# A three-stage kernel in which token numbers are sent four heads earlier, loop bounds and first stores change place, and the last output tile is stored in thirds

## The chip, the cores and the metric

The kernel runs on one core of a Trainium2 chip. Its time is device microseconds of that core; the smaller the better. The engines are PE (TensorE, matrix products; PEld is its weight load), DVE (VectorE), ACT (ScalarE), POOL (GpSimd) and SP (SyncE, which here only waits and issues DMAs). A "q" behind an engine's name (ACTq) is its sequencer: register, wait and DMA-issuing instructions. All share one on-chip memory, PE writes its sums into eight banks of its own, and order between engines is kept by semaphores alone.

## The reference

```python
scores = scale * q @ k^T ; masked by blocks of 64 ; attn = softmax(scores)
x = (attn @ v)                      # 4 batches x 8 heads x 576 tokens x 64 -> 2304 tokens x 512
logits = x @ w_gate ; noisy = logits + log1p(exp(x @ w_noise)) * noise
top2 of 8 experts per token, their weights = softmax over the two
x = sum over the two of weight * (relu(x @ w1[e]) @ w2[e])     # w1: 512 x 1024, w2: 1024 x 512
h = x @ w_in ; out = (h * clip(h + 3, 0, 6) / 6) @ w_out       # w_in: 512 x 2048, w_out: 2048 x 512
```

## The kernel before

**Precision.** Every product of the experts and of the last stage is made of three: each operand is split into a high part (an ACT copy, suffix `h`) and a low part (a DVE subtraction, suffix `l`), and PE adds high*high, high*low and low*high in one bank (`three`, L1528 to L1530). So each operand tile goes bank, ACT copy, DVE subtraction, PE.

**Attention.** PE runs through 32 heads. In the turn of head h it makes the row maxima of head h + 2, the scores of head h + 1 and the outputs of head h. ACT makes the high parts of q and k four heads ahead (`high_q`, L846, `high_k`, L851), puts the maxima into a row of the query tile (`max_row`, L857) and takes exponentials. POOL makes the low parts of q and k of each head (`low_parts`, L694 and L701), and behind heads 6, 9, ... 27 splits one unit of the first expert's weights (`split`, L680 and L684). SP loads q and k of a pair of heads (`load_qk`, L463 and L465), but only once POOL has made the low parts of the pair that used the buffer: for the pair of heads 30 and 31 that is the low part of head 27.

**Routing.** After the last head of a batch its logits are whole, and DVE does the routing of that batch in nine steps (`step`), laid between the row maxima of later heads by the table `STEP_AT`. For the first two batches DVE ends with an address for each of a batch's ten columns of (choice, tile of 128 tokens), and POOL sends the token numbers there by indirect DMAs, two per head from head `SEND_AT[b]` on (`send`, L734); behind each pair of sends it waits until both have landed. SP then reads the whole table back into `tab` (L562). The third batch is put into the table by one-hot products on PE (`table`, L1595) at head 30, the fourth after the first products of the expert stage. DVE adds table and product (`first_rows`, L1249), and with that the first 384 tokens of expert 0 are known: POOL gathers them (`gather`, L750) into `xg`.

**Experts.** The first expert has a tile of 384 tokens (`first_head`) and further ones of 256 (`more_part`), each other expert tiles of 640 (`expert_tile`). PE transposes gathered rows (L1692), multiplies with `w1` (`up`, into banks 5 to 7 in turn), and a step behind with `w2` (`down`, into banks 0 to 4). The results go over `ybuf` to `y_slots` in main memory (`y_store`, L927, issued by ACT). How many tiles an expert has is known only on the chip: each engine reads loop bounds into registers (`head_bounds`, L413 to L415, and `tile_bounds`, L428 and L429), as TENSOR_LOAD with two register instructions behind it.

**Last stage.** POOL gathers each token's two result rows (L810), DVE or POOL adds them, PE transposes (L1811), and six tiles of 384 tokens go through `w_in` and `w_out`. The output of a tile, 768 KB, is stored by one DMA of SP (L621).

## Time and profile before

| | |
|---|---|
| time, median of 3 runs | 1162.27 us (1161.24 to 1163.65) |
| the profiled execution | 1163.27 us, its span 1161.5 us |
| PE busy | 1123.1 us, 97% of the span |
| DVE, ACT, POOL busy | 43%, 35%, 22% |
| chain that ended last | PE 86%, POOL 4%, issue 3%, DVE 2%, ACTq 2% |
| stages (from the timeline) | attention to 244.6 us, first head of expert 0 to 293.7, its second part to 324.9, seven experts to 738.6, last stage to 1156.4 |

The time of an execution is its span and some 1.8 us around it. PE is the bound in every stage, so only time in which PE stands still or runs at the lower of its two clocks (1.2 and 2.4 GHz, in the profile 0.50 and 1.00) can be won.

### The profile page before, as it was taken

What the parts mean: (1) busy time and instruction counts of PE and PEld (TensorE: products, weight loads), DVE (VectorE), ACT (ScalarE), POOL (GpSimd) and SP (SyncE); (2) the same over time, 40 slices, a digit from 0 to 9 for tenths busy, and PEclk for the clock granted to TensorE, in tenths of its full rate; (3) what the DMA queues carried; (4) which work ended last, traced back from release to release, by engine and by line L of the source; (5) the groups of instructions that cost most, each with busy time, mean ns of one, the idle gap of its engine ahead of it and who ended that gap; (6) DMA issues with size and microseconds to landing.
All of it is one profiled execution on the core that took longest, in us unless ns stands there. A gap on an engine that the chain in (4) does not pass through costs nothing.

```text
span 1161.5 us, 18287 instructions
## 1 busy us (share of the span) xinstructions
PE 1123.1 (97%) x6632; PEld 1031.8 (89%) x6633; DVE 498.5 (43%) x1039; ACT 409.5 (35%) x763; POOL 253.9 (22%) x325
## 2 busy tenths in 40 slices
PE   5999999979899999999999999899999999999998
PEld 5999999979789888989998989799999999999997
DVE  6556566748234343333333333444333333333222
ACT  5555555424133232333333323333222222222222
POOL 8566576621020000000000002601000100100000
PEclk9999999989899999999999999899999999999999
DMA  8898877433454343434343434621011110100000
GB/s 191 214 226 192 186 171 160 92 124 118 112 190 164 118 163 119 163 117 152 127 149 121 155 119 154 197 65 37 33 31 46 37 42 22 36 27 0 28 1 28
DMA packets 88669, 128.61 MB, mean 111 GB/s; under 512 B 33500, under 2 KB 42972, under 8 KB 88608
## 3 DMA queue, kind: packets, MB, share of 16 engines
q1 hardware_dynamic: 75824, 95.54, 29.0%
q0 software_dynamic: 7280, 21.77, 6.4%
q10 hardware_dynamic: 5504, 10.49, 2.7%
q8 instruction: 38, 0.62, 0.2%
q14 instruction: 23, 0.19, 0.1%
HBM read 87.52 MB, written 31.06 MB: 102 GB/s over the span
## 4 chain that ended last, share of the span: by engine, by line
PE 86%; POOL 4%; issue 3%; DVE 2%; ACTq 2%; ACT 1%; DMA 1%; SPq 0%; POOLq 0%; DVEq 0%
PE bank L1528 24%; PE bank L1530 24%; PE bank L1529 24%; PE bank L1646 6%; PE bank L1562 2%; PE bank L1692 2%; PE bank L1628 2%; PE bank L1627 2%; POOL token_at L734 2%; PE bank L1575 1%; POOL k_hl L701 1%; POOL q_lh L694 1%; PE bank L1607 1%; PE bank L1811 1%; ACTq L429 1%
## 5 line engine op out<-in xcount | busy, mean ns | idle before, releaser
L1499 DVE SCALAR_TENSOR_TENSOR gg<-tt,bank 128x384 f32<-128x384 f32 x96 | 53.2, 554 | 202.2 <-ACT tt L1039 202.2
L1646 PE MATMUL bank<-v_aug,ex 128*128 128x128 f32 x960 | 129.3, 277 | 0.0
L1039 ACT ACTIVATE tt<-bank 128x384 f32<-128x384 f32 x96 | 47.2, 492 | 232.5 <-PE bank L1530 232.5
L1646 PEld LDWEIGHTS bank<-v_aug,ex 128*128 128x128 f32 x960 | 121.8, 192 | 2.4
L1106 DVE TENSOR_REDUCE negmax<-bank 128x1 fp32r<-128x576 f32 (+4 forms) x160 | 83.5, 540 | 83.3 <-PE bank L1562 79.3
L750 POOL DMA_INDIRECT xg<-x_rows,idx x37 | 36.2, 979 | 322.5 <-DVE xtl L1369 313.9
L867 ACT ACTIVATE ex<-bank 128x448 f32<-128x448 f32 (+2 forms) x128 | 61.0, 503 | 83.6 <-PE bank L1628 83.6
L1375 DVE SCALAR_TENSOR_TENSOR ht0l<-bank,ht0h 128x384 fp32r<-128x384 f32 (+1 forms) x64 | 31.4, 491 | 130.0 <-ACT ht0h L912 129.9
L912 ACT ACTIVATE ht0h<-bank 128x384 fp32r<-128x384 f32 (+1 forms) x64 | 28.0, 438 | 158.7 <-PE bank L1530 136.0
L1528 PE MATMUL bank<-xth,wa 128*128 128x384 f32 (+1 forms) x256 | 81.0, 316 | 2.6 <-DVE xtl L1369 1.5
L1530 PE MATMUL bank<-xth,wa 128*128 128x384 f32 (+1 forms) x256 | 80.6, 315 | 0.0
L1529 PE MATMUL bank<-xtl,wa 128*128 128x384 f32 (+1 forms) x256 | 80.4, 314 | 0.0
L1375 DVE SCALAR_TENSOR_TENSOR ht1l<-bank,ht1h 128x384 fp32r<-128x384 f32 (+1 forms) x64 | 31.4, 491 | 113.2 <-ACT ht1h L912 113.1
L1528 PE MATMUL bank<-xth,wb 128*128 128x384 f32 (+1 forms) x256 | 79.4, 310 | 0.1
L1530 PE MATMUL bank<-xth,wb 128*128 128x384 f32 (+1 forms) x256 | 79.3, 310 | 0.0
L1529 PE MATMUL bank<-xtl,wb 128*128 128x384 f32 (+1 forms) x256 | 79.1, 309 | 0.0
L912 ACT ACTIVATE ht1h<-bank 128x384 fp32r<-128x384 f32 (+1 forms) x64 | 28.0, 438 | 136.4 <-PE bank L1530 136.4
L810 POOL DMA_INDIRECT ga<-y_slots,route_tok x18 | 17.7, 982 | 254.9 <-PE bank L1811 234.9
L1562 PE MATMUL bank<-k_aux,q_aux 96*128 96x288 f32 (+2 forms) x192 | 60.1, 369 | 12.9 <-DVE k_aux L1066 7.4
L1528 PE MATMUL bank<-x2t0h,wa 128*128 128x384 f32 x192 | 66.7, 347 | 3.1 <-DVE x2t0l L1481 3.1
L1530 PE MATMUL bank<-x2t0h,wa 128*128 128x384 f32 x192 | 65.8, 343 | 0.0
L1529 PE MATMUL bank<-x2t0l,wa 128*128 128x384 f32 x192 | 65.6, 341 | 0.0
(227 smaller groups left out, 2925.5 us busy)
## 6 DMA issues: line engine op xcount, KB each, us to landing
stage<-in_moe_w SPq DMA_DIRECT2D x64, 512.0 KB, 3.8
y_slots<-ga SPq DMA_DIRECT2D x42, 256.0 KB, 3.7
k_raw<-in_k_t SPq DMA_DIRECT2D x30, 288.0 KB, 5.1
y_slots<-ybuf ACTq DMA_DIRECT2D x16, 512.0 KB, 3.6
v_tr<-in_v_t SPq DMA_DIRECT2D x16, 288.0 KB, 5.1
out<-obuf SPq DMA_DIRECT2D x6, 768.0 KB, 3.5
q_raw<-in_q_t SPq DMA_DIRECT2D x15, 288.0 KB, 4.1
k_aux<-k_hl SPq DMA_DIRECT2D x30, 144.0 KB, 2.8
```

The source lines that it names most:

```text
L750: g.indirect_dma_start(out=xg[:, j, :], out_offset=None, in_=x_rows[0:known, :], in_offset=bass.IndirectOffsetOnAxis(ap=cols, axis=0),).th ...
L867: a.activation(ex[h % 2][:, lo:hi], st_view(h, n, lo, hi), ACT.Exp, scale=SCALE).then_inc(exp_done, 1)
L912: a.activation(ht[f % 2][0][:, 0:cols], bank[:, at_bank, 0:cols], ACT.Relu).then_inc(h_hi, 1)
L1039: a.activation(tt[:], bank[:, 3 + f % 4, 0:T2], ACT.Relu, bias=0.5, scale=1.0 / 6.0).then_inc(relu_ready, 1)
L1106: d.reduce_max(negmax[h % 2][:, at[0], at[1]:at[1] + 1], max_view(t), AX.X, negate=True).then_inc(max_done, 1)
L1375: d.scalar_tensor_tensor(out=at[1], in0=bank[:, at_bank, 0:cols], scalar=0.0, in1=at[0].bitcast(F32), op0=ALU.max, op1=ALU.subtract).then_ ...
L1499: d.scalar_tensor_tensor(out=gg[f % 2][:], in0=tt[:], scalar=1.0, in1=bank[:, 3 + f % 4, 0:T2], op0=ALU.min, op1=ALU.mult).then_inc(g_read ...
L1528: t_.matmul(dst, ah, bh, start=start, stop=False)
L1529: t_.matmul(dst, ah, bl, start=False, stop=False)
L1530: return t_.matmul(dst, al, bh, start=False, stop=stop)
L1562: last = t_.matmul(view[:, c0:c1], q_aux[0:MROW, r, t * P:(t + 1) * P], k_aux[0:MROW, r, c0:c1], start=True, stop=True)
L1646: last = t_.matmul(bank[:, O_BANK + i, t * ON:t * ON + WN], ex[h % 2][:, at:at + P], v_all[pair % 2][:, v_at:v_at + WN], start=c == 0, sto ...
```

## The change

- **Sends.** `STEP_AT` is rewritten: the routing of the first batch ends at head 16 and not 19, that of the second at head 22 and not 27, and `SEND_AT` goes from heads 24 and 29 to 20 and 25. All ten pairs of sends now stand between low parts; before, seven did, and three pairs came behind the last head.
- **First head.** The first tile's products of `up` use banks 7, 5, 6 in turn, and the first of them (`first_up`) does the eight products that need only the high parts before it waits for the low parts.
- **Bounds.** ACT and DVE read `head_bounds` in the middle of `first_head`, behind two of its five last transposes; ACT also reads the tile numbers of experts 1 and 2 there, and later reads one number per expert (`first_tile`), inside the tile before. Its loop over experts is written out. DVE reads its last bounds behind the first `x2` units.
- **First stores.** The two stores of `first_head` are issued by SP and not ACT; `weights` of DVE comes behind the second part of expert 0, and the zero tile is made by POOL in another buffer. SP sends the route table only before the last expert's loads.
- **Last stage.** `first_in` does the high parts' products first; the last tile's output is stored in thirds, the third by ACT.

```diff
@@ tables
-        STEP_AT = [[H * b + 11 + n for n in range(9)] for b in range(B - 2)] + [[27] * 3 + [28] * 3 + [29] * 2]
+        STEP_AT = [[11, 12, 12, 13, 13, 14, 15, 16, 16], [19] * 3 + [20] * 3 + [21] * 2 + [22],
+                   [27] * 3 + [28] * 3 + [29] * 2]
-        SEND_AT = [STEP_AT[0][8] + 5, STEP_AT[0][8] + 5 + NT]
+        SEND_AT = [20, 20 + NT]
+        HEAD_AT = [5 + (f + 2) % 3 for f in range(FC)]
-        TAIL_BANKS = [5 + (FC + n) % 3 for n in range(SUB)]
+        TAIL_BANKS = [5 + (FC + n + 2) % 3 for n in range(SUB)]
@@ SP
+            sp.wait_ge(y_act, 1)
+            sp.wait_ge(y_dve, 1)
+            store_head(0, 0, 2)
+            sp.wait_ge(y_act, 2)
+            store_head(2 * P, 2, 3)
+            zero_tile(0)
+            with sp.Fori(1, E - 1) as e:
+                load_expert(e, False, 1)
             sp.wait_ge(route_ready, 1)
...
-            zero_tile(0)
-            with sp.Fori(1, E - 1) as e:
-                load_expert(e, False, 1)
-            total = load_expert(E - 1, True, E - 1)
+            total = load_expert(E - 1, True, E - 1)
+            sp.wait_ge(route_stored, 16 * (B + 1))
...
+            for j, (done, n) in enumerate(((o2_act, 2 * NT2 - 1), (o2_dve, NT2))):
+                sp.wait_ge(done, n)
+                sp.dma_start(out_v[:, (NT2 - 1) * S2 + j, :], obuf[:, j, :]).then_inc(out_stored, 16)
@@ POOL, behind the gathers of the first head's last two tiles
+            g.memset(zeros[:], 0.0).then_inc(zeros_ready, 1)
@@ ACT, first_head
                 for n, j in enumerate(TAIL_TURNS):
                     t_unit_hi(LEAD + FC + n, TAIL_BANKS[n], j)
+                    if n == SUB - LEAD - 1:
+                        act.wait_ge(slots_ready, 1)
+                        bounds = head_bounds(act), [first_tile(act, e) for e in (1, 2)]
...
-                act.wait_ge(y_act, 1)
-                act.wait_ge(y_dve, 1)
-                y_store(0, 0, 0, 2)
-                act.wait_ge(y_act, 2)
-                y_store(2 * P, 0, 2, 3)
@@ ACT, expert_tile, and the loop over experts
+                        if part == 1 and f == 6 and e + 2 <= E:
+                            after = first_tile(act, e + 2)
-                lo, hi = tile_bounds(act, e, least)
-            _, total = tile_bounds(act, E - 1)
@@ DVE, first_head
+                    if n == SUB - LEAD - 1:
+                        dve.wait_ge(slots_ready, 1)
+                        bounds = head_bounds(dve)
-                weights()
                 y_out(2, 1)
-                dve.wait_ge(route_ready, 1)
-                d.memset(zeros[:], 0.0).then_inc(zeros_ready, 1)
...
                 more_part(k)
+            weights()
@@ PE
+            def first_up():
+                dst = bank[:, HEAD_AT[0], 0:HEAD]
+                pe.wait_ge(h_hi, LEAD)
+                for c in range(DC):
+                    for n, w in enumerate(w1_at(0, c, 0)):
+                        t_.matmul(dst, w, xt[0][:, c, 0:HEAD], start=c == n == 0, stop=False)
+                pe.wait_ge(h_lo, LEAD)
+                for c in range(DC):
+                    last = t_.matmul(dst, w1_at(0, c, 0)[0], xt[1][:, c, 0:HEAD], start=False, stop=c == DC - 1)
+                last.then_inc(h_ready, 1)
```

On POOL, from the low parts of head 20 on (`L694` and `L701` before are `L715` and `L722` after). Before:

```order
L701 TENSOR_TENSOR k_hl<-k_raw,k_hl 64x288 x2
L694 TENSOR_TENSOR q_lh<-q_raw,q_aux 64x288 x2
L701 TENSOR_TENSOR k_hl<-k_raw,k_hl 64x288 x2
L680 CAST wa<-stage 128x1024
L684 TENSOR_TENSOR wa<-stage,wa 128x256 x4
L694 TENSOR_TENSOR q_lh<-q_raw,q_aux 64x288 x2
L701 TENSOR_TENSOR k_hl<-k_raw,k_hl 64x288 x2
```

After:

```order
L722 TENSOR_TENSOR k_hl<-k_raw,k_hl 64x288 x2
L755 DMA token_at<-token_id,address 20480x1 x2
L715 TENSOR_TENSOR q_lh<-q_raw,q_aux 64x288 x2
L722 TENSOR_TENSOR k_hl<-k_raw,k_hl 64x288 x2
L701 CAST wa<-stage 128x1024
L705 TENSOR_TENSOR wa<-stage,wa 128x256 x4
L755 DMA token_at<-token_id,address 20480x1 x2
L715 TENSOR_TENSOR q_lh<-q_raw,q_aux 64x288 x2
L722 TENSOR_TENSOR k_hl<-k_raw,k_hl 64x288 x2
```

A pair of sends now stands behind the low parts of each of the heads 20 to 29. On ACT, the end of `first_head`, from its five copies of transposed rows on. Before:

```order
L908 ACTIVATE xth<-bank 128x4x128 x5
L922 ACTIVATE ybuf<-bank 128x512 x2
L927 DMA y_slots<-ybuf 128x2x512
L927 DMA y_slots<-ybuf 128x512
L413 TENSOR_LOAD head_parts
L413 ISA x2
L414 TENSOR_LOAD head_parts
```

After:

```order
L931 ACTIVATE xth<-bank 128x4x128 x2
L415 TENSOR_LOAD head_parts
L415 ISA x2
L416 TENSOR_LOAD head_parts
L416 ISA x2
L417 TENSOR_LOAD head_parts
L417 ISA x2
L436 TENSOR_LOAD tile
L436 ISA x2
L436 TENSOR_LOAD tile
L436 ISA x2
```

Behind these stand the other three copies and the two of `ybuf`; the two DMAs are gone from ACT.

## Rows read from the trace of the kernel before

**Rows 1.** Waits of PE: who waited for whom, us in total, times, longest.

```profile
PE bank L1528 <- DVE ht0l L1375: 7.7, 6, 5.4
```

**Rows 2.** Windows: length, busy (instructions) of PE, PEld, DVE, ACT, POOL, clock, DMA.

```profile
254.17:259.11 4.94, 4.94 (x15) 4.94 (x16) 2.85 (x15) 0.49 (x1) 0.00 (x0) 0.50 0.82 322
263.20:265.31 2.11, 2.11 (x14) 2.11 (x13) 2.08 (x10) 0.00 (x0) 0.00 (x0) 1.00 0.01 4
300.14:306.97 6.83, 4.86 (x16) 4.28 (x17) 0.76 (x2) 0.66 (x2) 0.00 (x0) 0.50 0.58 159
743.88:750.70 6.82, 5.99 (x19) 6.00 (x20) 2.30 (x4) 1.57 (x4) 5.29 (x6) 0.50 0.68 223
```

**Rows 3.** Timeline of PE, attention's end: start, length, instruction, idle before.

```profile
239.97 4.65 PE L1646 MATMUL bank<-v_aug,ex 128*128 128x128 f32 x40
248.24 0.66 PE L1692 MATMUL bank<-ident,xg 128*128 128x128 f32 x4 [3.62 <-DMA xg<-x_rows,idx_all]
...
254.17 0.66 PE L1528 MATMUL bank<-xth,wa 128*128 128x384 f32 x1 [1.51 <-DVE xtl L1369]
```

**Rows 4.** Timelines of PE, DVE and POOL, from table product to first gather.

```profile
236.78 1.29 PE L1595 MATMUL bank<-row_tok,col_hot 128*128 128x160 f32 x10
...
243.72 0.16 DVE L1249 TENSOR_TENSOR idx_all<-tab,bank 128x3 int32<-128x3 f32 x1 [7.61 <-DMA tab<-token_at]
...
244.70 0.99 POOL L750 DMA_INDIRECT xg<-x_rows,idx_all  x1 [4.00 <-DMA x_rows<-xo]
```

**Rows 5.** Chain that ended last (start, length, what), the third gather.

```profile
247.25 4.26 DMA xg<-x_rows,idx_all
```

**Rows 6.** Timeline of POOL in attention.

```profile
137.64 1.56 POOL L701 TENSOR_TENSOR k_hl<-k_raw,k_hl 64x288 fp32r<-64x288 f32 x2 [0.53 <-ACT k_hl L851]
...
181.69 0.96 POOL L734 DMA_INDIRECT token_at<-token_id,address  x1 [0.30 <-issue]
...
193.60 1.55 POOL L694 TENSOR_TENSOR q_lh<-q_raw,q_aux 64x288 fp32r<-64x288 f32 x2 [1.26 <-DMA token_at<-token_id,address]
195.22 1.56 POOL L701 TENSOR_TENSOR k_hl<-k_raw,k_hl 64x288 fp32r<-64x288 f32 x2
...
198.00 2.79 POOL L684 TENSOR_TENSOR wa<-stage,wa 128x256 fp32r<-128x256 f32 x4
```

**Rows 7.** Waits of POOL for landed sends: total, times, longest.

```profile
POOL q_lh L694 <- DMA token_at<-token_id,address: 16.1, 7, 4.0
```

**Rows 8.** Timelines of SP, ACT and PE: loads for heads 30 and 31.

```profile
197.50 1.30 SPq L465 DMA_DIRECT2D k_raw<-in_k_t  x2
...
205.60 0.67 ACT L846 ACTIVATE q_aux<-q_raw 64x576 fp32r<-64x576 f32 x1
...
208.30 0.42 PE L1627 MATMUL bank<-q_lh,k_hl 128*128 128x384 f32 x1
```

**Rows 9.** DMA issues of the page: count, KB each, us to landing.

```profile
k_raw<-in_k_t SPq DMA_DIRECT2D x30, 288.0 KB, 5.1
...
out<-obuf SPq DMA_DIRECT2D x6, 768.0 KB, 3.5
```

**Rows 10.** Timeline of ACT at the end of the first head.

```profile
290.96 1.58 ACT L908 ACTIVATE xth<-bank 128x512 fp32r<-128x512 f32 x3 [1.87 <-PE bank L1692]
```

**Rows 11.** Chain that ended last, from there to the second part.

```profile
297.82 1.58 ACTq L413
...
301.22 0.39 ACT ht0h L912
```

**Rows 12.** Waits of PE between 330 and 740 us.

```profile
PE bank L1528 <- DVE ht0l L1375: 2.3, 5, 0.8
```

**Rows 13.** Timeline of ACT and PE, start of the last stage.

```profile
741.80 1.57 ACT L1020 ACTIVATE x2t0h<-bank 128x512 fp32r<-128x512 f32 x3 [2.56 <-PE bank L1811]
...
744.71 0.68 PE L1528 MATMUL bank<-x2t0h,wa 128*128 128x384 f32 x1 [3.07 <-DVE x2t0l L1481]
```

**Rows 14.** Timeline of SP, the last output's DMA.

```profile
1157.55 0.37 SPq L621 DMA_DIRECT2D out<-obuf  x1
```

More of the change, by code:

```diff
@@ L592, in load_expert, with store_head @@
                 return hi
+            def store_head(row, j0, j1):
+                rows = y_slots[row:row + (j1 - j0) * P, :].rearrange("(j p) d -> p j d", p=P)
+                sp.dma_start(rows, ybuf[:, j0:j1, :]).then_inc(y_stored[0], 16)
+            sp.wait_ge(y_act, 1)
[6 more added lines that the diff above has]
+                load_expert(e, False, 1)
             sp.wait_ge(route_ready, 1)
@@ L615, in _ @@
             out_v = out.rearrange("(m p) d -> p m d", p=P)
[L616 to L622 removed]
+            with sp.Fori(0, NT2 - 1) as i:
+                wait_reg(o2_act, 2 * i + 2)
+                wait_reg(o2_dve, i + 1)
+                sp.dma_start(out_v[:, bass.ds(i * S2, S2), :], obuf[:]).then_inc(out_stored, 16)
+            for j, (done, n) in enumerate(((o2_act, 2 * NT2 - 1), (o2_dve, NT2))):
+                sp.wait_ge(done, n)
+                sp.dma_start(out_v[:, (NT2 - 1) * S2 + j, :], obuf[:, j, :]).then_inc(out_stored, 16)
+            sp.wait_ge(out_stored, 16 * (NT2 - 1 + S2))
             sp.wait_ge(y_stored[0], 32 * E)
@@ L951, in first_head @@
                 y_out(3, 2)
[L952 to L956 removed]
+                return bounds
             def more_part(k):
@@ L969, in more_part, with expert_tile @@
                 y_store(HEAD + MORE * k, 1, LEAD, SUB)
-            def expert_tile(t, slot):
+            def expert_tile(e, t, slot):
+                after = None
                 base = uses_before(t, more)
@@ L998, in expert_tile @@
                 y_store(row + HEAD, 1, LEAD, SUB)
-            first_head()
-            act.wait_ge(slots_ready, 1)
-            parts, extra, more = head_bounds(act)
+                return after
+            (parts, extra, more), (lo, hi) = first_head()
             with act.Fori(0, parts) as k:
                 more_part(k)
-            def expert_tiles(e, slot, least):
-                lo, hi = tile_bounds(act, e, least)
+            for e in range(1, E):
                 with act.Fori(lo, hi) as t:
-                    expert_tile(t, slot)
-            expert_tiles(1, 1, 1)
-            with act.Fori(1, E // 2) as e2:
-                for par in range(2):
-                    expert_tiles(2 * e2 + par, par, 2)
-            _, total = tile_bounds(act, E - 1)
+                    after = expert_tile(e, t, e % 2)
+                lo, hi = hi, after
+            total = lo
             def x2_unit_hi(tile, par, j, at_bank=7):
@@ L1055, in _ @@
             rows_out(NT2 - 1)
+            act.wait_ge(o2_act, 2 * NT2)
+            act.dma_start(out.rearrange("(m p) d -> p m d", p=P)[:, NM - 1, :], obuf[:, S2 - 1, :]
+                          ).then_inc(out_stored, 16)
         @block.vector
@@ L1448, in expert_tile @@
                 y_out(ready + 4, 3)
-            first_head()
-            parts, _, more = head_bounds(dve)
+            parts, _, more = first_head()
             with dve.Fori(0, parts) as k:
                 more_part(k)
+            weights()
             def expert_tiles(e, slot, least):
@@ L1487, in _ @@
                 x2_unit_lo(0, 0, j, 5 + j)
+            _, total = tile_bounds(dve, E - 1)
             for u in range(HEAD_UNITS):
@@ L1827, in down, with first_in @@
                         last.then_inc(o2_ready, 1)
+            def first_in():
+                dst = bank[:, 3, 0:T2]
+                pe.wait_ge(x2_hi, S2)
+                for c in range(DC):
+                    for n, w in enumerate(w_in_at(c, 0)):
+                        t_.matmul(dst, w, x2t[0][0][:, c, :], start=c == n == 0, stop=False)
+                pe.wait_ge(x2_lo, S2)
+                for c in range(DC):
+                    last = t_.matmul(dst, w_in_at(c, 0)[0], x2t[0][1][:, c, :], start=False, stop=c == DC - 1)
+                return last
             def mlp_tile(i, par, first=False, last=False):
-                pe.wait_ge(x2_lo, S2 * i + S2)
+                if not first:
+                    pe.wait_ge(x2_lo, S2 * i + S2)
                 for f in range(F2C):
@@ L1837, in mlp_tile @@
                         pe.wait_ge(y_act, 3 * total + more)
-                    for c in range(DC):
-                        product = three(bank[:, 3 + f % 4, 0:T2],
-                                        (w_in_at(c, f), [x[:, c, :] for x in x2t[par]]), c == 0, c == DC - 1)
+                    if first and f == 0:
+                        product = first_in()
+                    else:
+                        for c in range(DC):
+                            product = three(bank[:, 3 + f % 4, 0:T2],
+                                            (w_in_at(c, f), [x[:, c, :] for x in x2t[par]]), c == 0, c == DC - 1)
                     product.then_inc(h2_ready, 1)
```

29 lines of the change are left out of this document (12 added, 17 removed).

## The prediction

> **What bounds the kernel now.** I read first the engines' shares: PE is busy 97% of the span, so I looked for its idle time and for its slow clock. The waits of PE [rows 1] put the largest sum, 7.7 us in 6 waits, on the low part of the experts' hidden tile, with 5.4 us in one of them. The windows [rows 2] show where the granted clock is 0.50, the 1.2 GHz level: the reader is to compare 15 products in 4.94 us at 0.50 (0.32 us each) with 12 in 2.11 us at 1.00 (0.176 each, two more reach into the window). Each slow stretch lies behind a pause of PE. The timelines [rows 3, 13] then give the three places: behind attention PE ends at 244.62, first transposes at 248.24, and has its first product at 254.17; between the first head of expert 0 and its second part it stands 5.4 us [rows 1]; at the start of the last stage it stands 3.07 us ahead of 744.71. The chains [rows 5, 11] say what runs there: a DMA of gathered rows, and ACT's reads of loop bounds.
>
> The sum is made against the profiled execution, 1163.3 us; the median of the runs is 1.0 lower, so I take 1.0 off at the end.
>
> **A. Start of the first head.** POOL can gather once DVE has added table and product. The product ends at 236.78 + 1.29 = 238.07, but DVE stands 7.61 us for the table's load, until 243.72, because sends were still under way behind the last head [rows 4]. With all sends ahead of head 30 the product is what is late next: `first_rows` at 238.1, first gather 0.98 later (244.70 against 243.72), 239.1, the third 2.55 behind it (247.25 against 244.70), at 241.65, landed after 4.26 at 245.9 [rows 5]. PE's attention ends at 244.6 [rows 3]; the last transpose ends about 246.4, ACT copies (0.52, a third of 1.58 in rows 10) until 247.1, and `first_up` needs only that: first product at 247.2 and not 254.17, 7.0 us. The clock now has no pause of 3.6 us ahead of it; at full clock the 16 products of the slow stretch save 16 x 0.145 = 2.3 us [rows 2]. DVE's routing steps of the last batch come 0.1 late. A = 9.2.
>
> **S. The price of sends in attention.** POOL has much less room there than its 22% suggests. A pair of sends costs two issues of 0.96 with 0.30 ahead of each [rows 6], 2.6 with their edges, and the wait for landing, 16.1 / 7 = 2.3 us [rows 7]: 4.9. Low parts take 3.2 a head and a split 3.9 to 4.0 (from 196.78 to 200.79) [rows 6]. The low parts of head 20 end at 139.2 [rows 6]. Up to those of head 27 there come now 7 pairs, 7 low parts and 2 splits: 139.2 + 7 x (4.9 + 3.2) + 7.8 = 203.7. Before, they ended at 195.22 + 1.56 = 196.78 and SP issued the load of q and k for heads 30 and 31 right behind; its second k went out at 198.15 and landed 5.1 later, at 203.2 [rows 8, 9]. ACT took q at 205.60, and the scores that come behind ACT's row of maxima began at 208.30 [rows 8]: some 2.4 + 1.1 = 3.5 us of slack. So S = 203.7 - 196.8 - 3.5 = 3.4 at the mean wait. At 1.26 for every wait [rows 6] POOL ends head 27 at 196.4 and S = 0; at 4.0 [rows 7] it ends at 215.6, S = 15.3. The sends behind heads 21, 23, 25 fall onto the loads of q and k of their pair, where a landing takes longest, so I take a value above the mean: S = 6. All of S is time of PE; a slow clock in its stalls would in part run beside POOL's arrears.
>
> **B. From the first head to the second part.** Before, ACT's chain is: wait for DVE's `weights`, two store issues, then three bound reads from 297.82 to 301.06, then the first hidden tile at 301.22 [rows 11]; DVE's low part ends at 302.06 and PE goes on at 302.1. After, the reads stand behind the second transpose copy. They are five: 3.2 us for these three, and two tile numbers more, for which I take 0.86 each (read and register instructions, mean of those in the trace). From 288.6 to 293.5 ACT reads; it had 1.87 us of idle there [rows 10], so the last three copies (1.58) begin at 293.5 and not 290.96, and DVE ends its last low part at 295.8. PE waits for that, since `more_part` begins only when all transposes are split: 295.8 and not 293.7, a wait of 2.1 that takes the place of one of 5.4. Two steps of `up` (3.0) bring it to 298.8, where the first hidden tile is ready, against 302.1: 3.3. In 300.14:306.97 the clock was 0.50 [rows 2]; 6 products of 512 columns at 0.43 and not 0.23 and 10 of 256 at 0.21 and not 0.12 cost 2.1, which a pause of 2.1 should spare. B = 5.4. Fewer or quicker reads (0.53 each at best) would make it 7.5, five at the price of L413 (1.83 with its register work) 1.2 without the clock.
>
> The Trainium skill ("DMA: Bandwidth & Descriptors", Latency and other measured facts) gives such a tensor_load a floor of about 600 ns. The trace has L413 at 1.58 us [rows 11], above it, and ACT's shortest reads below it. By the page the five reads alone would be 3.0 us and with their register work 4.3, an estimate, and B 0.6 larger.
>
> The stores that SP now issues go out at the same 296 us or so; SP has nothing else then. POOL's zero tile lies in POOL's idle time.
>
> **C. Between experts.** In 330 to 740 us PE waited 2.3 us in five waits for the hidden low part [rows 12], of which the bound reads of ACT behind its store make all but 0.3 (a slow store issue inside a tile). The reads now lie in the tile, where ACT waits for PE. Another 0.3 goes at expert 1, but there DVE's `weights` (2.8 us) and its own reads now come ahead of the hidden tile, for a wait of about 0.6. C = 1.7 - 0.2 = 1.5.
>
> **D. Start of the last stage.** ACT copies at 741.80 because two reads stand ahead [rows 13]; without them at 740.05, the third when its transpose is there (DVE adds its rows 1.0 sooner), until 741.7. `first_in` starts then and not at 744.71: 3.0. Of the slow stretch 743.88:750.70 [rows 2] some 18 products x 0.145 = 2.6 are spared. What is late next: the first `down` now comes about 4.2 us behind the start, while the chain of two ACT and two DVE operations, behind a weight subtraction on DVE, needs some 5: 0.8 back. D = 4.8.
>
> **E. The end.** The last DMA is issued at 1157.55 and lands 3.5 later [rows 9, 14]. The third of 256 KB goes out from ACT at 1157.1 and should land in 2.1 to 2.8 (stores of 256 and 512 KB in a quiet stretch): E = 1.3, between 0.6 and 1.9.
>
> The Trainium skill ("DMA: Bandwidth & Descriptors", Measured) speaks against thirds: batch DMAs to 1 MiB and more, since each has about 2 us of fixed cost. If the three ran one behind the other, each 2.6 us by the page's formula (an estimate), the end would come 2 us later than before. The first two have their data 1.3 and 0.5 us sooner, so I expect them to overlap; no run before this shows three.
>
> **Sum.** 9.2 + 5.4 + 1.5 + 4.8 + 1.3 = 22.2, less S = 6: 16.2. 1163.3 - 16.2 - 1.0 = 1146.1; I say 1146.
>
> **The rivals.**
> - No arrears (17%): waits under 1.9 us, S about 0. For it: four of PE's last heads before ran without a wait though POOL was behind. Against it: the arithmetic of rows 6 and 7. 1140.
> - Large arrears (17%): S = 12, waits near 3.5. For it: the loads of q and k and the sends now press on each other. 1152.
> - The clock falls all the same (11%): pauses of 0.5 to 2.1 us stay at A, B and D, and each slow stretch costs 2.1 to 2.6. The rows show falls only behind longer ones. 1153.
> - The reads are dear (6%): five at L413's price put B at 1.2. 1150.
> - POOL becomes the bound of attention (3%), the other side: low parts of head 30 end at 139.2 + 10 x (4.9 + 3.2) + 11.8 = 232.0 at the mean wait, and PE needed them at 230.3. Each us more of wait adds 10. From a wait of 4.4 us on, S is above the 22.2 won and the kernel is slower: with 4.5 us and one slow stretch that is not regained, 1165. Against it: the longest of seven was 4.0.
> - The gather does not come sooner (3%), since something else than the table holds it: only the smaller parts, less S: 1153; with B's reads dear as well, 1158 or no change (3%).
> - My forecast has 40%, with 1143 to 1149 of its own.
>
> Two kernels within 0.2% cannot be told apart here. The range that leaves 2 in 10 out is 1139 to 1154. Faster 0.95, same 0.02, slower 0.03.
>
> **What would show it.** POOL's rows: waits behind sends of heads 20 to 29, low parts of head 27 near 204, PE waits of some us in heads 25 to 28 that are not there before. First gather 5 us ahead of attention's end plus a product some 3 us behind that end. Clock at 1.00 at all three places. A wait of about 2 us ahead of the second part, on the low part of transposed rows. One output DMA on ACT as the last to land. I am wrong if PE stands in attention over 10 us, if any of the slow stretches is still there, or if the span's end is no nearer to the last product.

## The result, and the profile after

The changed kernel took 1155.92 us in the median of 5 runs (1153.85 to 1156.85), the kernel before in the same runs 1162.27: a ratio of 0.9943, with a 95% interval of 0.9928 to 0.9959. It is 6.4 us faster, not 16, and lies above the range of 1139 to 1154. The profiled execution is the 1153.85 one, with a span of 1152.1 us against 1161.5: its gain is 9.4, 3 us more than that of the medians, so the stages below add up to 9.4 (9.3 in the rounded figures).

Each stage runs between two events of PE that both traces have:

| stage | before | after | change | forecast |
|---|---|---|---|---|
| start to the end of attention | 244.6 | 261.2 | +16.6 | S: +6 |
| to the first product of expert 1 | 80.3 | 63.9 | -16.4 | A, B: -14.6 |
| experts, to the end of their products | 413.5 | 410.7 | -2.8 | C: -1.5 |
| last stage, to PE's last product | 417.9 | 413.0 | -4.9 | D: -4.8 |
| to the end of the span | 5.1 | 3.3 | -1.8 | E: -1.3 |

So the parts that were to gain gave 25.9 us where 22.2 were expected, and attention took 16.6 back where 6 were expected. The waits of PE in the changed kernel (engine, line, what it waited for: total, times, longest), which answer to rows 1:

```profile
PE bank L1667 <- DMA v_aug<-in_v: 9.3, 3, 5.0
PE bank L1583 <- DVE k_aux L1087: 7.4, 1, 7.4
PE bank L1583 <- DVE negmax L1127: 6.2, 7, 1.8
PE bank L1870 <- ACT x2t0h L1038: 1.2, 1, 1.2
...
PE bank L1730 <- ACT xth L931: 0.8, 1, 0.8
PE bank L1549 <- DVE ht0l L1396: 0.8, 1, 0.8
PE bank L1549 <- DVE xtl L1390: 0.5, 1, 0.5
```

The 7.7 us of waits for the hidden tile's low part have shrunk to 0.8. New is the first line, which was no line of rows 1: the outputs of attention wait for v. The places, in PE's timeline:

```profile
184.84 0.58 PE L1667 MATMUL bank<-v_aug,ex 128*128 128x128 f32 x1 [4.97 <-DMA v_aug<-in_v]
...
204.80 0.58 PE L1667 MATMUL bank<-v_aug,ex 128*128 128x128 f32 x1 [2.97 <-DMA v_aug<-in_v]
...
221.83 0.38 PE L1667 MATMUL bank<-v_aug,ex 128*128 128x128 f32 x1 [1.36 <-DMA v_aug<-in_v]
...
263.62 0.59 PE L1730 MATMUL bank<-xth,wa 128*128 128x384 f32 x2 [0.78 <-ACT xth L931]
...
301.59 0.39 PE L1549 MATMUL bank<-xth,wa 128*128 128x256 f32 x1 [0.54 <-DVE xtl L1390]
```

And the windows, as in rows 2 (busy time of each engine, then the granted clock, DMA share, GB/s):

```profile
184.16:190.99 6.83, 6.15 (x25) 5.97 (x26) 1.45 (x3) 1.43 (x3) 6.10 (x9) 0.50 0.22 49
204.64:208.06 3.42, 3.26 (x14) 3.16 (x15) 0.69 (x1) 0.03 (x1) 2.84 (x4) 0.50 0.73 178
248.00:260.00 12.00, 12.00 (x104) 11.94 (x104) 6.25 (x26) 4.33 (x10) 2.88 (x3) 1.00 0.24 65
300.00:307.00 7.00, 6.46 (x44) 5.68 (x43) 2.98 (x6) 2.45 (x6) 2.10 (x3) 1.00 0.51 168
743.00:751.00 8.00, 7.68 (x38) 6.58 (x38) 3.98 (x7) 3.92 (x7) 5.04 (x4) 1.00 0.86 303
```

The three slow stretches of rows 2 are gone. Two others have come, behind the pauses of 4.97 and 2.97 us. PE's waits in attention behind 100 us add up to 11.4 (the 9.3 for v, 2.1 for DVE's maxima), and 10.25 us at half clock cost up to 5.1: 16.5 at most, against 16.6 measured.

Then POOL, from head 20 on. Its waits between 138 and 262 us answer to rows 7, and the times from issue to landing of its sends go with them:

```profile
POOL q_lh L715 <- DMA token_at<-token_id,address: 34.8, 10, 6.1
...
DMA to landing us min/median/max: 2.0/4.0/7.0
```

Before, it was 16.1 in 7 (rows 7) and 2.0/2.6/4.9. Its timeline, where the first two pairs, a cheap third one and the last low parts of attention are:

```profile
140.56 1.17 POOL L755 DMA_INDIRECT token_at<-token_id,address  x1 [0.31 <-POOL k_hl L722]
142.04 0.97 POOL L755 DMA_INDIRECT token_at<-token_id,address  x1 [0.30 <-issue]
148.11 1.55 POOL L715 TENSOR_TENSOR q_lh<-q_raw,q_aux 64x288 fp32r<-64x288 f32 x2 [5.10 <-DMA token_at<-token_id,address]
...
155.58 1.00 POOL L755 DMA_INDIRECT token_at<-token_id,address  x1 [0.28 <-POOL wa L705]
156.89 1.00 POOL L755 DMA_INDIRECT token_at<-token_id,address  x1 [0.30 <-issue]
163.94 1.55 POOL L715 TENSOR_TENSOR q_lh<-q_raw,q_aux 64x288 fp32r<-64x288 f32 x2 [6.06 <-DMA token_at<-token_id,address]
...
168.61 0.99 POOL L755 DMA_INDIRECT token_at<-token_id,address  x1 [0.30 <-issue]
170.84 0.79 POOL L715 TENSOR_TENSOR q_lh<-q_raw,q_aux 64x288 fp32r<-64x288 f32 x1 [1.25 <-DMA token_at<-token_id,address]
...
245.98 1.55 POOL L722 TENSOR_TENSOR k_hl<-k_raw,k_hl 64x288 fp32r<-64x288 f32 x2
```

From 140.6 to 247.5 POOL waits for nothing but its own sends: ten pairs are 60.2 us of these 107. From the end of the work before it to the start of the work behind it, a pair takes 7.9 us in the mean where SP's load of q and k runs beside it (five of the ten, 6.6 to 8.6), and 4.2 where not. Last, SP's queue in the same stretch, the issues that belong to heads 22 to 27:

```profile
167.03 0.46 SPq L494 DMA_DIRECT2D k_aux<-k_hl  x1
167.53 0.60 SPq L495 DMA_DIRECT2D q_lh<-q_aux  x1
174.04 0.65 SPq L469 DMA_DIRECT2D q_raw<-in_q_t  x1
174.73 1.29 SPq L471 DMA_DIRECT2D k_raw<-in_k_t  x2
176.06 0.59 SPq L476 DMA_DIRECT2D v_tr<-in_v_t  x1
176.70 0.99 SPq L483 DMA_DIRECT2D v_aug<-in_v  x2
```

SP stands 5.9 us, until POOL's low parts of head 23 end at 174.0 and free the buffer of q and k. The load of v for heads 22 and 23, whose own buffer is free, is issued behind that, at 176.70, and PE waits for it until 184.84. The last of the three waits for v has the same form, and the chain that ended last (start, length, what) runs through it:

```profile
210.95 1.57 POOL k_hl L722 x2
...
212.54 0.65 SPq L469
...
216.22 5.57 DMA v_aug<-in_v
...
221.83 0.94 PE bank L1667 x6
```

Ahead of 212.5 this chain follows POOL, sends and their waits included; behind 221.8 it runs through PE, and from 239.2 to 245.9 through DVE's maxima and routing steps; POOL is not in it again before the gathers.

### The profile page after: what moved, and what is told of

Same layout as the page of the kernel before. It is cut to its first block, busy times and chain, and to the rows that moved or that the text cites. A ratio compares the mean times of both kernels' runs of the same rounds, so it can differ in the third digit from the quotient of the medians.

```text
span 1152.1 us, 18243 instructions
## 1 busy us (share of the span) xinstructions
PE 1119.3 (97%) x6632; PEld 1029.0 (89%) x6633; DVE 503.2 (44%) x1038; ACT 409.3 (36%) x762; POOL 251.9 (22%) x326
## 4 chain that ended last, share of the span: by engine, by line
PE 88%; POOL 4%; issue 3%; DVE 3%; DMA 1%; ACT 1%; SPq 0%; DVEq 0%; ACTq 0%; POOLq 0%
PE bank L1549 24%; PE bank L1551 24%; PE bank L1550 24%; PE bank L1667 6%; PE bank L1583 2%; PE bank L1713 2%; PE bank L1649 2%; PE bank L1648 2%; PE bank L1596 1%; POOL token_at L755 1%; POOL k_hl L722 1%; POOL q_lh L715 1%; PE bank L1845 1%; DVE negmax L1127 1%; PE bank L1628 1%
## 5 line engine op out<-in xcount | busy, mean ns | idle before, releaser
L1667 PE MATMUL bank<-v_aug,ex 128*128 128x128 f32 x960 | 132.5, 281 | 9.3 <-DMA v_aug<-in_v 9.3
L1667 PEld LDWEIGHTS bank<-v_aug,ex 128*128 128x128 f32 x960 | 124.8, 196 | 12.2 <-DMA v_aug<-in_v 9.7
L1549 PE MATMUL bank<-xth,wa 128*128 128x256 f32 (+1 forms) x252 | 78.2, 310 | 1.6 <-issue 1.1
L1551 PE MATMUL bank<-xth,wa 128*128 128x256 f32 (+1 forms) x252 | 78.0, 309 | 0.0
L1550 PE MATMUL bank<-xtl,wa 128*128 128x256 f32 (+1 forms) x252 | 77.8, 309 | 0.0
L715 POOL TENSOR_TENSOR q_lh<-q_raw,q_aux 64x288 fp32r<-64x288 f32 x64 | 50.7, 809 | 69.8 <-DMA token_at<-token_id,address 34.8
L1549 PE MATMUL bank<-x2t1h,wa 128*128 128x384 f32 x192 | 65.2, 339 | 0.0
L1551 PE MATMUL bank<-x2t1h,wa 128*128 128x384 f32 x192 | 64.8, 337 | 0.0
```

The lines of the kernel that those rows point to most:

```text
L715: last = g.tensor_tensor(q_lh[0:DH, r, part], q_raw[par][:, i, part], q_aux[0:DH, r, part].bitcast(F32), ALU.subtract)
L1549: t_.matmul(dst, ah, bh, start=start, stop=False)
L1550: t_.matmul(dst, ah, bl, start=False, stop=False)
L1551: return t_.matmul(dst, al, bh, start=False, stop=stop)
L1667: last = t_.matmul(bank[:, O_BANK + i, t * ON:t * ON + WN], ex[h % 2][:, at:at + P], v_all[pair % 2][:, v_at:v_at + WN], start=c == 0, sto ...
```

## The experiments

The first question was whether the sends in attention are the whole difference, and whether the other parts are worth what they seem.

**The changed kernel with the sends where they were.**

```diff
-        STEP_AT = [[11, 12, 12, 13, 13, 14, 15, 16, 16], [19] * 3 + [20] * 3 + [21] * 2 + [22],
+        STEP_AT = [[H * b + 11 + n for n in range(9)] for b in range(B - 2)] + [[27] * 3 + [28] * 3 + [29] * 2]
-        SEND_AT = [20, 20 + NT]
+        SEND_AT = [STEP_AT[0][8] + 5, STEP_AT[0][8] + 5 + NT]
```

> The changed kernel with the two tables of before (routing steps at heads 11 to 19 and 19 to 27, sends from heads 24 and 29), all else as changed. Theory (the sends between low parts made POOL late, and nothing else cost anything): attention ends at 244.6 us again and not at 261.2; the first gather is late again, so of the first head's gain of 8.7 some 0.7 stays; about 1145 us. Rival (some other edit of the change lengthens attention, or the sum of the others is small): attention still ends above 250, or the time is at 1155 or above.

Measured: 1144.88 us, ratio 0.9847 (0.9831 to 0.9863). Attention ends at 244.8. Between its end and the second part of expert 0 it takes 47.5 us, and the changed kernel 40.4.

**The kernel before with the new sends alone** (the two lines the other way round).

> The kernel before with only the two new tables (routing steps and sends from heads 20 and 25). Theory: attention ends near 261 us with two stretches of the slow clock in it, the first product of the first head comes some 3 us behind it and not 9.5; about 1171 us, slower than before by 0.7%. Rival (sending sooner gains by itself and the loss has another cause): 1155 or less.

Measured: 1173.87 us, ratio 1.0103 (1.0079 to 1.0126): this part by itself makes the kernel 1% slower. With the rest of the change there, the earlier sends win 7.1 us behind attention and cost 16.4 in it: 9.3 net by the profiles, 11.0 by the medians (1155.92 against 1144.88). By themselves they win 8.7 on the same way (49.1 to 40.4) and cost 18.5 in attention, which ends at 263.1. This way takes 40.4 with and without the other edits of the first head: once the sends are early, these edits together add nothing to it.

**v ahead of q and k in SP's queue.** Of attention's loss, 9.3 us are waits for v, so here SP loads v first at each head.

```diff
+                    if h >= 6:
+                        load_v(pair - 1)
                     if pair + 1 < PAIRS:
-                        load_qk(pair + 1)
                         load_vt(pair + 1)
-                    if h >= 6:
-                        load_v(pair - 1)
+                        load_qk(pair + 1)
```

> The changed kernel, in which SP issues the loads of v and of its transpose ahead of those of q and k of the next pair, in each even head. Theory 1 (the load of q and k waits for POOL's low parts at the head of SP's queue, and the v load behind it comes late for PE's outputs): PE's waits of 5.0, 3.0 and 1.4 us on v are gone, attention ends at 250 to 257 us, the rest of POOL's arrears now shows as waits on scores; about 1150 us. Theory 2 (v is late since the DMA engines are crowded, or POOL's low parts are what decides anyway): attention ends at 261 as now, 1156 us.

Measured: 1157.60 us, ratio 0.9951 (0.9934 to 0.9968), no difference from the changed kernel. The total is misleading. The waits for v are gone, but PE's timeline has this at the start of attention, where q and k are now issued at 20.85 behind a v_tr load that waits, and not at 15.07:

```profile
29.95 0.66 PE L1648 MATMUL bank<-q_lh,k_hl 128*128 128x384 f32 x1 [5.05 <-issue]
```

With the slow clock behind it (0.50 from 29.84 to 36.67) head 17 is 8.2 us late (146.6 against 138.5); at the end of attention (261.4) it is only 0.2 late. So the time is near that of theory 2 and the mechanism is not: the order won late what it lost early. That had to be taken apart, below.

**Sends two heads later.**

```diff
-        SEND_AT = [20, 20 + NT]
+        SEND_AT = [22, 22 + NT]
```

> The changed kernel with sends from heads 22 and 27, still all between low parts or behind the last. With 6.0 us a pair, as the trace after has it, POOL ends the low parts of head 27 near 204 us, 4 late, and those of head 31 some 6 to 8 late; attention ends near 251, about 1147 us. If the price of a pair is again that of before (4.9), attention ends near 246 and the time is 1142. If the place of the sends does not matter but their number does, 1156.

Measured: 1148.85 us, ratio 0.9880 (0.9863 to 0.9896). The low parts of head 27 end at 204.9 as forecast, but attention ends at 254.7, 3.7 later than forecast, with two waits for v (2.5 and 2.9 us). So its loss is 10.1 and not 16.6, and PE waits for the gather again (1.0 us at 255.65). Of the three places that were run, the old one, at 1144.88, is the best.

The next kernels change what POOL pays, with the sends as early as in the change.

**Twenty sends in three groups.**

```diff
-                for b, at in enumerate(SEND_AT):
-                    if at <= h < at + NT:
-                        send(b, (2 * (h - at), 2 * (h - at) + 1))
-                        pool.wait_ge(tokens_sent, 16 * NK * b + 32 * (h - at + 1))
-            send(1, range(2 * (BH - SEND_AT[1]), NK))
+                for b, ks in {20: [(0, range(NK))], 24: [(1, range(4))], 28: [(1, range(4, NK))]}.get(h, ()):
+                    send(b, ks)
+                    pool.wait_ge(tokens_sent, 16 * (NK * b + ks[-1] + 1))
```

> The changed kernel, but its 20 sends go out in three groups (ten behind head 20, four behind head 24, six behind head 28), with one wait for landing behind each group. Theory (POOL's own time sets the end of attention: it works or waits for its own sends without a gap from 140.3 to 247.5 us, 60.3 us of it for ten pairs): three groups cost about 20 x 1.28 for the issues and three last landings of 2 to 7 us, some 38 us together instead of 60; low parts of head 31 then end near 232 and PE is no longer held up: attention ends at 245 to 247 and the time is 1138 to 1141. Rival (it is the traffic of twenty sends that slows the loads of q, k and v, whoever waits for them): the loads come as late as before, attention ends over 255 and the time stays above 1149.

Measured: 1141.58 us, ratio 0.9819 (0.9801 to 0.9838). That is 0.6 above the range. Attention ends at 248.4, 1.4 later than forecast, with one wait for v:

```profile
PE bank L1665 <- DMA v_aug<-in_v: 1.9, 1, 1.9
PE bank L1581 <- DVE negmax L1125: 0.8, 1, 0.8
```

The same twenty sends over the same memory cost 3.8 us of attention and not 16.6, and 31.6 us of POOL and not 60.2: the sends' traffic was not the cost, POOL's waits for it were.

**The same ten pairs, two behind each even head**, each with its own wait.

```diff
+                if h >= 20 and h % 2 == 0:
+                    for n in (h - 20, h - 19):
+                        if n < NK:
+                            send(n // (NK // 2), (2 * (n % (NK // 2)), 2 * (n % (NK // 2)) + 1))
+                            pool.wait_ge(tokens_sent, 32 * (n + 1))
```

> The changed kernel with its ten pairs of sends and a wait for landing behind each pair as before, but two pairs behind each even head (20 to 28) and none behind odd ones. SP loads q and k of the next pair of heads right behind the low parts of an odd head. Theory (a pair costs 7.7 us where it runs beside that load and 4.0 where it does not): only the first pair or two meet a load, ten pairs cost 43 to 48 us instead of 60.3, low parts of head 31 end near 233 to 236, and the time is 1141 to 1145. Rival (pairs cost 6 us wherever they stand, since there are twice as many in attention): no change from the changed kernel, 1154 to 1157.

Measured: 1153.00 us, ratio 0.9917 (0.9901 to 0.9934). The first half of the expectation held: the ten pairs wait 17.7 + 6.8 = 24.5 us and not 34.8 (POOL's waits, this kernel), and the low parts of head 31 end at 235.9 and not 247.5.

```profile
POOL token_at L755 <- DMA token_at<-token_id,address: 17.7, 5, 5.3
POOL q_lh L715 <- DMA token_at<-token_id,address: 6.8, 5, 1.9
```

So a pair's price hangs on the load beside it. The time missed the theory's 1141 to 1145, and PE's waits in attention (100 to 260 us) and SP's timeline say why:

```profile
PE bank L1667 <- DMA v_aug<-in_v: 8.7, 3, 5.0
...
174.01 0.65 SPq L469 DMA_DIRECT2D q_raw<-in_q_t  x1
...
176.68 0.98 SPq L483 DMA_DIRECT2D v_aug<-in_v  x2
```

The low parts of head 23 still end at 174.0 (four pairs ahead of them take 20.2 us, as three do in the changed kernel), so v comes at the same moment and PE waits 4.98 us where it waited 4.97. POOL's work at the end was relieved by 11.6 us, and attention ended only 1.7 earlier (259.6). A later deadline had been relieved, not the first.

**v first, but only from head 20 on.**

```diff
+                    if h >= 20:
+                        load_v(pair - 1)
+                        if pair + 1 < PAIRS:
+                            load_vt(pair + 1)
                     if pair + 1 < PAIRS:
                         load_qk(pair + 1)
-                        load_vt(pair + 1)
-                    if h >= 6:
-                        load_v(pair - 1)
+                    if h < 20:
+                        if pair + 1 < PAIRS:
+                            load_vt(pair + 1)
+                        if h >= 6:
+                            load_v(pair - 1)
```

> The changed kernel, but from head 20 on SP issues the load of v ahead of that of q and k (up to head 18 in the old order, so that the start of attention is as it was). Theory (two chains are late in attention: v, which stands on SP's queue behind the load of q and k that waits for POOL's low parts, and POOL itself, which has work or waits for landings without a gap until the low parts of head 31): the waits of PE for v (5.0, 3.0, 1.4 us) go, POOL's end stays the bound, a little sooner since pairs of sends cost 5.1 to 5.4 us in that order and not 6.0: low parts of head 31 end at 240 to 243, attention ends at 251 to 255, the time is 1146 to 1150. Rival (only POOL counts and v's waits ran beside its arrears): no change, 1154 to 1157.

Measured: 1148.22 us, ratio 0.9868 (0.9851 to 0.9885), 7.7 us faster than the changed kernel in the medians (5.7 in the spans of the profiles) by loads that change places. Attention ends at 255.9, 0.9 above the range and 5.3 sooner than in the changed kernel, the low parts of head 31 at 242.3. There is no wait for v from 100 us on. PE's and POOL's timelines:

```profile
200.09 0.41 PE L1654 MATMUL bank<-q_lh,k_hl 128*128 128x384 f32 x1 [3.71 <-issue]
...
241.61 0.42 PE L1654 MATMUL bank<-q_lh,k_hl 128*128 128x384 f32 x1
```

```profile
239.08 1.53 POOL L721 TENSOR_TENSOR q_lh<-q_raw,q_aux 64x288 fp32r<-64x288 f32 x2
240.69 1.56 POOL L728 TENSOR_TENSOR k_hl<-k_raw,k_hl 64x288 fp32r<-64x288 f32 x2
```

With v out of the way the load of q and k itself is late: it is issued at 191.93, when the low parts of head 25 are done, ACT stands 4.87 us for it until 198.46, and PE 3.71, with the clock at 0.50 from 200.68 to 204.10. So the load that the prediction looked at is the second deadline: with the first one gone, attention is still 11.3 us longer than before the change. The low parts at 239.08 and 240.69 are those of head 31. At heads 28 to 30 PE's scores start 2.6 to 3.2 us behind the end of POOL's low parts (head 30: 239.0 and 241.6), in the changed kernel too (244.3 and 246.9); in the kernel with two pairs behind even heads these gaps are 8 to 13 us. So the low parts come close to being the bound there themselves, but no wait of PE shows that they are it: the one beside them (1.6 us at 240.69, and 1.1 at 245.98 in the changed kernel) ends with a row maximum of DVE, which stands behind DVE's routing steps.

**Three groups and v first from head 20 on.** The two edits together.

> Sends in three groups, and from head 20 on v ahead of q and k in SP's queue. Theory: both chains are relieved; of the 3.6 us that attention is still longer than before the change with three groups, the 1.9 of the wait for v go: 1139 to 1140.5. Rival (with three groups v is late for another reason, or the later loads of q and k cost what v gains): 1141 to 1143.

Measured: 1139.96 us (1139.71 to 1141.58), ratio 0.9804 (0.9790 to 0.9817). It is 22.4 us faster than the kernel before in the same runs. Waits of PE from 100 us to the end of attention at 246.7:

```profile
PE bank L1587 <- DVE negmax L1131: 1.3, 2, 0.8
```

The last experiments ask which edit earned which of the gains.

**The last output in one DMA again**, without ACT's store.

```diff
-            for j, (done, n) in enumerate(((o2_act, 2 * NT2 - 1), (o2_dve, NT2))):
-                sp.wait_ge(done, n)
-                sp.dma_start(out_v[:, (NT2 - 1) * S2 + j, :], obuf[:, j, :]).then_inc(out_stored, 16)
+            sp.wait_ge(o2_act, 2 * NT2)
+            sp.wait_ge(o2_dve, NT2)
+            sp.dma_start(out_v[:, (NT2 - 1) * S2:NT2 * S2, :], obuf[:]).then_inc(out_stored, 16)
```

> The changed kernel with the last tile's output stored by one DMA behind the last of its results, as before. Theory (thirds brought the end nearer, as the profile after shows: 3.3 us between PE's last product and the end instead of 5.1): 1.5 to 2 us slower than the changed kernel, 1157 to 1158, all of it behind PE's last product. Rival (the end is nearer for another cause, since loads or zero rows were out of the way): same as the changed kernel within 0.5.

Measured: 1156.71 us, ratio 0.9955 (0.9938 to 0.9972), which overlaps the interval of the changed kernel. The times cannot tell the two apart, the profiles can: from PE's last product to the end of the span 4.6 us (1149.62 to 1154.25), against 3.3 (1148.83 to 1152.12). Thirds are worth 1.3.

**ACT's bound reads back in front of each loop.**

```diff
-                    if n == SUB - LEAD - 1:
-                        act.wait_ge(slots_ready, 1)
-                        bounds = head_bounds(act), [first_tile(act, e) for e in (1, 2)]
...
+            act.wait_ge(slots_ready, 1)
+            parts, extra, more = head_bounds(act)
...
+                lo, hi = tile_bounds(act, e, min(e, 2))
                 with act.Fori(lo, hi) as t:
```

> The changed kernel with ACT's bound reads back in front of each loop (three behind the first head, two ahead of each expert's tiles, two ahead of the last stage), all else as changed. Theory (the reads are most of B, all of C and part of D): the second part of expert 0 waits 2 to 4 us for its hidden tile, with a slow stretch of the clock if the pause is long enough, waits of 0.3 to 0.8 come back in each expert, and the last stage begins 1.5 us later: 5 to 8 us slower, 1161 to 1164. Rival (the stores that left ACT and DVE's weight subtraction that left the first head are what shortened the wait): under 3 us slower, 1156 to 1159.

Measured: 1161.63 us, ratio 0.9993 (0.9984 to 1.0003), 5.7 us slower than the changed kernel: the total of the theory, but not its places. From attention's end to the first wait at expert 1 it loses 0.2 us. The experts lose 2.6, the start of the last stage 1.7, and the slow clock there (743.77 to 747.19) most of the 1.2 behind it:

```profile
PE bank L1865 <- ACT x2t0h L1033: 2.9, 1, 2.9
PE bank L1544 <- DVE ht0l L1391: 2.8, 6, 0.7
```

**ACT's two stores back**, and none of them on SP.

```diff
                 y_out(3, 2)
+                act.wait_ge(y_act, 1)
+                act.wait_ge(y_dve, 1)
+                y_store(0, 0, 0, 2)
+                act.wait_ge(y_act, 2)
+                y_store(2 * P, 0, 2, 3)
                 return bounds
```

> The changed kernel with the two stores of the first head's results issued by ACT again (behind a wait for DVE's and its own results), not by SP. Theory (the stores and the wait for DVE that stands ahead of them held ACT; with the reads put back alone, the second part of expert 0 lost only 0.2 us): ACT comes to its first hidden tile of the second part 1.2 to 2.5 us later, and PE waits 0.5 to 2 us for it at about 305: 0.5 to 2 us slower than the changed kernel, 1156.5 to 1158. Rival (the place of the stores does not count, only DVE's weight subtraction does): no change, 1155 to 1156.5.

Measured: 1156.21 us, ratio 0.9936 (0.9910 to 0.9961), no difference that can be told from the changed kernel.

**DVE's weight subtraction back in the first head.**

```diff
+                weights()
                 y_out(2, 1)
                 return bounds
...
                 more_part(k)
-            weights()
```

> The changed kernel with DVE's weight subtraction (2.8 us) back in the first head, ahead of its last store of results, the stores on SP and the reads early. Theory (DVE's weight subtraction was the largest part of the 5.4 us wait, since it comes ahead of all that DVE does for the second part): the wait of PE for the low part of the hidden tile comes back with 1 to 3 us, and the 0.8 at expert 1 goes: 0.5 to 3 us slower from the first head to the second expert, 1156 to 1159. Rival (DVE has room there): no change, or 0.5 faster since the wait at expert 1 goes.

Measured: 1154.57 us, ratio 0.9939 (0.9915 to 0.9962), again no difference. From attention's end to the wait at expert 1 the four kernels take 69.0 (changed), 69.2 (reads back), 70.2 (stores back) and 69.0 (weights back). In none does a wait of over 1.6 us stand ahead of the second part. The kernel with the sends alone, which has all three things where they were before, has the old wait in full:

```profile
311.97 0.79 PE L1529 MATMUL bank<-wa,ht0h 128*128 128x512 f32 x1 [5.39 <-DVE ht0l L1376]
```

Put back alone, the weights show only as a wait that changes place: 0.45 ahead of the second part's hidden tile at 305.55, and none at expert 1.

## Why the prediction was wrong, step by step

**S, which decides.** The step said that a pair of sends costs 4.9 us, that the low parts of head 27 end at 203.7, and that only the load of q and k for heads 30 and 31 is late by it: S = 6; measured is 16.6. By its own sign the prediction was wrong here: PE stands over 10 us in attention (11.4). Two things in the step failed.

- The price of a pair was mis-sized: 6.0 in the mean, over all ten as over the seven pairs ahead of head 27, whose low parts ended at 212.5. The mean of rows 7 comes from seven pairs of which three met a load of q and k; now five of ten meet one, as POOL, once behind, ends an odd head's low parts just when SP waits for them, and SP and POOL then issue together. The prediction named these pairs and added 2.6 us for them; at its own limit for head 27 (200.3), 212.5 makes S = 12.2.
- The limit was the wrong one. It was taken from one place and one load (rows 8). SP's queue is in order, and the load of v for heads 22 and 23 stands behind that of q and k, which waits for head 23's low parts. The prediction counted what is queued behind POOL's wait and not what is queued behind SP's. This limit is earlier; its waits of 5.0, 3.0 and 1.4 us and the two slow stretches are some 14.4 of the 16.6. Against the later limit of q and k it costs 5.3 us by the profiles and 7.7 by the medians, as the kernel with v first from head 20 on shows. In the kernel with pairs behind even heads POOL ends its last low parts 11.6 us sooner, those of head 23 at the same 174.0, and attention still ends at 259.6.

"A slow clock in its stalls would in part run beside POOL's arrears" failed too: the 16.6 are only reached if the clock's 5.1 count in full.

The Trainium skill ("DMA: Bandwidth & Descriptors", Queues, rings and completion order) says that a DMA engine takes turns between the queues for which it has work, a packet at a time. By that rule a small send should wait behind packets of the q, k and v loads and grow dearer beside them; the trace agrees, with landings of up to 7.0 us beside the loads of q and k, where the others take 2.0 to 3.8. The Trainium skill ("Perfetto Trace Analysis", DMA Instruction — SWDGE (GPSIMD)) says that the end shown for such an instruction is the end of writing descriptors and not of moving the data. The trace agrees here too: the twenty instructions take 0.90 to 1.17 us each, and what differs between 24.5 and 34.8 us stands only in the idle time of the instruction behind them.

**The rivals.** "Large arrears" named waits near 3.5 us and S = 12 for 1152. The waits were 3.48 (34.8 / 10), and in its mechanism this rival came nearest, though its S and its time are both too small. "POOL becomes the bound of attention" wanted waits of over 4.4 us in the mean, which were not reached; POOL sets the end through SP's queue, and the low parts themselves were close to it in heads 28 to 30 without a wait of PE that shows it. "The clock falls all the same" was wrong for A, B and D in the changed kernel; the clock fell in attention, which it did not name. In the two kernels with three groups it did fall at D, behind a pause of 1.2 us (last section).

**A** (9.2) held: less the wait of 2.1 named under B, it was to shorten the way from attention's end to the second part by 7.1, and it was 8.7 (49.1 to 40.4), since that wait was 0.54. The first product comes 2.4 us behind attention's end (forecast 2.6). The kernel with the sends back gives 7.1 of it to the sends, the kernel with the sends alone all 8.7.

**B** (5.4) came out larger, and its cause was wrong. The way from the second part to expert 1 is 7.7 shorter (31.2 to 23.5), which with the wait ahead of it makes 7.2. PE waits 0.54 and not 2.1: ACT's five reads took 0.47 to 0.56 us for the first three and 0.27 for each of the two tile numbers (rows of L415 to L417 and L436), 3.4 us with register work (295.62 to 299.02) where 4.9 were counted. The slow clock was spared as forecast. But the 5.4 us of rows 1 was not the reads: DVE's weights, ACT's wait for them, two stores and three reads were in one chain, and each one of the three can be put back for 0 to 1.2 us, while the kernel with the sends alone, which keeps all three, waits 5.4. It was the sum that was too long; what any one of them earns there by itself is little or nothing. No kernel has two of the three put back, and the one that keeps all lacks the other edits of the first head too, so which of them together make the wait is open.

**C** (1.5) was 2.8, with 2.6 of it shown by the reads put back. **D** (4.8) was 4.9: `first_in` starts at 739.11, 3.3 us behind the first of the transposes ahead of it (forecast 741.7 - 738.5 = 3.2), and the wait at the first `down` was 0.32 for the 0.8 named. **E** (1.3) was 1.8 in the profile, and 1.3 by the kernel with one store. The three lie over each other: SP's two are issued from 1148.19 on and land at 1150.2 and 1151.0, ACT's is issued at 1149.49 and lands at 1151.7. The Trainium skill ("DMA: Bandwidth & Descriptors", Measured) has the rule to batch DMAs to 1 MiB and more, and states it for loads issued from GpSimd and for their share of peak bandwidth. The prediction's estimate from it, an end some 2 us later (three times 2.6 us from 1.3 us sooner on make it 3.0), would hold only if the three ran one behind the other; the trace shows them side by side, and decides.

**Sum.** Of the miss of 9.9 us in the medians, S is 10.6 to the bad, the other parts 3.7 to the good, and the rest, 3.0, lies between the profiled executions and the medians: this profile of after is 2.1 below its median, that of before 1.0 above. The mean granted clock was 0.996 in the profiled execution and 0.994 to 0.995 in the other four, so these spent more time at half clock; where, no trace shows. Taking a sum of one execution for the median is good to some 3 us here, which is half of this change.

**What stays open.** No kernel here has the sends this early and no wait of POOL behind them. So how much of the last 2.0 us of attention in the best kernel is POOL's, and how much DVE's denser routing steps (0.8 us at 107.7 in most kernels with them, none in the one without), is argued from places alone. The same holds for the 2.1 us of waits for DVE in the 16.6 of the changed kernel.

## What to carry to other kernels

When a slow engine is given more to do, list every queue in which something stands behind a wait for that engine, and take the earliest deadline of all of them. Here it was a load of v that needed nothing from POOL. The mean price of a DMA holds for the transfers that it had beside it; where a step is moved beside other loads, take the rows that had such a load beside them (5.4 to 6.6 us for a pair before, not 4.9) as the likely value and not as the upper bound. And where an engine must wait for small transfers, group them: twenty sends with three waits cost 5.6 to 6.2 us of waiting where ten waits cost 34.8.

## What of the hardware was not expected

- A send of POOL, the same instruction on the same amount of data, lands after 2.0 to 7.0 us. Ten issued one behind the other at 1.27 us each end with a wait of 1.2 us, that of a pair with no load beside it; the longest wait behind any of the three groups is 2.7 to 2.9 us.
- The granted clock fell at 726.67 in the best kernel, to 0.50 for 3.41 us, with PE busy from 725.72 on; ahead of that stand waits of 0.4 and 1.2 us. In the kernel with three groups alone it did so at 727.58. All other kernels with the edits of the last stage have these same waits there (one of them, with the reads put back, 2.9 in place of 1.2), and of these only the one with 2.9 has a fall. The last stage is 1.1 us longer in both (414.1 against 413.0). These two are also the only kernels whose clock had not fallen before, in attention or behind it. The four other runs of the best kernel have a mean granted clock of 1.000, the profiled one 0.998, so the fall is probably not in each execution. No run explains it.

```profile
725.72 2.13 PE L1874 MATMUL bank<-x2t0h,wa 128*128 128x384 f32 x8 [1.21 <-ACT x2t0h L1042]
```

```profile
726.67:730.08 3.41, 3.41 (x12) 3.41 (x12) 1.69 (x2) 0.49 (x1) 2.42 (x3) 0.50 0.35 93
```
